# First-layer input written by ScalarE in bank layout, with new orders of gate, ranks, solves and tiles

### Which function is being tuned?

```python
# delta-rule attention: q, k, v (4, 8, 768, 48), beta (4, 8, 768)
for t in range(S):
    y[:, :, t] = einsum('bhd,bhde->bhe', q[:, :, t], state)
    v_old = einsum('bhde,bhd->bhe', state, kt)
    state = state + bt * einsum('bhd,bhe->bhde', kt, vt - v_old)      # kt normalised
x = y.transpose(0, 2, 1, 3).reshape(3072, 384)
h = x @ w_in                                   # (384, 2048)
x = maximum(0.01 * h, h) @ w_out               # (2048, 384)
# one expert of 8 for each token
logits = x @ w_gate; e_idx = argmax(logits); gate_w = softmax(logits)[e_idx]
out = gate_w * sigmoid(x @ w_output_gate)[e_idx] * (relu(x @ w1[e_idx]) @ w2[e_idx])
```

### Which lines change?

The 384 channels are now laid out as the output banks are. Rows 0 to 47 and 64 to 111 of the three contraction blocks hold the first three heads of either half, written there by ScalarE out of PSUM; rows 48 to 63 and 112 to 127 hold a third each of the fourth head, brought by six transfers for each half group. The rows of `w_in` are loaded in the same arrangement by twelve transfers. The list of the order changes: gates go to the end of their group, ranks come alone, the subtraction `ks` comes before `inverse`, the filler before the solves is longer, and one diagonal-score block is cut in two. The scatter's last row but one goes last, and only it waits for the last addition. The mark of an expert tile has a semaphore of its own, and the next tile is transposed before the mark is taken.

```diff
-XT_PARTS = [(h, lo, hi) for h in range(H) for lo, hi in ...
+FILL = D // KD
+XT_PARTS = [(a, k) for k in range(KD) for a in range(2)]
-TILE_DMAS = 16 * (NB + 1)
+TILE_DMAS = 16 * NB
-FIRST_MOVES = 5
+FIRST_MOVES = 3
...
     else:
-        mlp(2.6)
-        out.append(("gate", g - 1, 0))
         mlp(3.9)
         out.append(("rank", g - 1, 0))
-        mlp(5.2 if g == 1 else 2.6)
+        mlp(6.5)
     if g + 1 < NG:
+        out.append(("ks", g + 1, 0))
         out.append(("inverse", g + 1, 0))
-        out.append(("ks", g + 1, 0))
-        mlp(2.6)
+        mlp(2.6 if g == 0 else 5.2)
...
                 out.append(("diag", g + 2, 0))
+                mlp(2.0)
+                out.append(("diag", g + 2, 1))
                 out.append(("norms", g + 2, 0))
...
-    if g == NG - 1:
+    if g + 1 < NG:
+        right_done = PIECES - LEFT_ONLY * HB
+        out.extend(("mlp", g, i) for i in range(n, right_done + HB))
+        out.append(("gate", g, 0))
+        n = right_done + HB
+    else:
...
 def move_y(eng, g, half, parts):
-            for h, lo, hi in parts:
...
+            for a, k in parts:
+                dst = xt[a * HI + D:(a + 1) * HI, (2 * g + half) % 3, k, :].rearrange("p (b t) -> p b t", b=2)
+                eng.dma_start(dst, y3[a * HI + k * FILL:a * HI + (k + 1) * FILL, 2 * half:2 * half + 2, :]).then_inc(xt_loaded[half], 16)
...
+            def load_win():
                 for i in range(2 * KD):
+                    k, a = divmod(i, 2)
                     if i >= 2:
+                        wait(win_loaded[i % 2], 32 * (i // 2))
+                    sp.dma_start(win[a * HI:a * HI + D, k, :], w_in[(a * PAIRS + k) * D:(a * PAIRS + k + 1) * D, :]).then_inc(win_loaded[i % 2], 16)
+                    at = (a * PAIRS + KD) * D + k * FILL
+                    sp.dma_start(win[a * HI + D:(a + 1) * HI, k, :], w_in[at:at + FILL, :]).then_inc(win_loaded[i % 2], 16)
...
 def scatter_rows(i):
-                pool.wait_ge(x2_added, ADDED * (2 * g + hi // 2))
+                pool.wait_ge(x2_added, ADDED * (2 * g + hi // 2) - 1)
                 pool.sem_inc(pool_passed, 1)
-                for s in range(lo, hi):
+                for s in [*range(lo, hi - 2), hi - 1, hi - 2]:
+                    if s == hi - 2:
+                        pool.wait_ge(x2_added, ADDED * (2 * g + hi // 2))
+                        pool.sem_inc(pool_passed, 1)
...
 def copy_y(g, half):
-                act.copy(yt[0:PW, half * RH:(half + 1) * RH, :].rearrange("p (b r) t -> p b (r t)", b=2),
-                         att[0:PW, 2 * half:2 * half + 2, :]).then_inc(y_copied, 1)
+                banks = att[0:PW, 2 * half:2 * half + 2, :]
+                act.copy(xt[0:PW, (2 * g + half) % 3, :, :].rearrange("p k (b t) -> p b k t", b=2),
+                         banks[:, :, 0:KD * P].rearrange("p b (k t) -> p b k t", k=KD))
+                act.copy(y3[0:PW, 2 * half:2 * half + 2, :], banks[:, :, KD * P:]).then_inc(y_copied, 1)
...
 # VectorE, expert tiles
                     dve.wait_ge(h2_mm, i * 2 + 1)
                     dve.tensor_scalar(h2[:, 0:NF2 // 2, :], ..., ALU.max).then_inc(relu_lo, 1)
+                    dve.wait_ge(h2_mm, i * 2 + 2)
+                    dve.wait_ge(tile_loaded, i * TILE_DMAS + 2 * TILE_DMAS)
+                    turn_tile()
                     dve.wait_ge(mark_copied, i + 2)
                     dve.wait_ge(y_free, i + 1)
                     dve.tensor_copy(token[:, :], mark[:, 1:2])
                     dve.tensor_copy(weight[:, :], mark[:, 0:1]).then_inc(mark_taken, 1)
-                    dve.wait_ge(h2_mm, i * 2 + 2)
-                    dve.wait_ge(tile_loaded, i * TILE_DMAS + 2 * TILE_DMAS)
-                    turn_tile()
                     dve.wait_ge(mark_taken, i + 1)
+                    dve.wait_ge(mark_loaded, i * 16 + 32)
                     dve.tensor_copy(mark[:, :], xmark).then_inc(mark_copied, 1)
...
 def diag_scores(g, pieces):
-                for r in range(R):
+                for r in range(pieces[0] * RH, pieces[-1] * RH + RH):
...
 def ranks(i):
+                if i < NG - 1:
+                    pe.wait_ge(x2_added, ADDED * 2 * (g + 1))
```

More of the change, by code:

```diff
@@ L70 @@
 PLAN = 11
-XT_PARTS = [(h, lo, hi) for h in range(H) for lo, hi in
-            ([(h * D, (h + 1) * D)] if h * D // P == ((h + 1) * D - 1) // P
-             else [(h * D, ((h + 1) * D) // P * P), (((h + 1) * D) // P * P, (h + 1) * D)])]
+FILL = D // KD
+XT_PARTS = [(a, k) for k in range(KD) for a in range(2)]
 XT_DMAS = 16 * len(XT_PARTS)
-TILE_DMAS = 16 * (NB + 1)
+TILE_DMAS = 16 * NB
 EXPERT_DMAS = 16 * (NB + 1)
-FIRST_MOVES = 5
+FIRST_MOVES = 3
 KT_DMAS = 16 * (1 + 4 * NB)
@@ L192, in build @@
         yt = views["yt"].rearrange("p (r t) -> p r t", r=R)
+        y3 = views["yt"][:, 0:B * P].rearrange("p (b t) -> p b t", b=B)
         win_all = sb("win", [P, KD * F1])
@@ L292, in build @@
         w_loaded = [sem(f"w_loaded{i}") for i in range(NE)]
-        tile_loaded = sem("tile_loaded"); xt2_ready = sem("xt2_ready")
+        tile_loaded = sem("tile_loaded"); mark_loaded = sem("mark_loaded"); xt2_ready = sem("xt2_ready")
         h2_mm = sem("h2_mm"); relu_lo = sem("relu_lo"); relu_hi = sem("relu_hi")
@@ L361, in load_tile @@
                               slots[first, q * QW:(q + 1) * QW].rearrange("(t j) c -> j t c", t=NB)).then_inc(tile_loaded, 16)
-            eng.dma_start(xmark, slots[first, MARKS:ROW]).then_inc(tile_loaded, 16)
+            eng.dma_start(xmark, slots[first, MARKS:ROW]).then_inc(mark_loaded, 16)
         def experts_tiles(eng, e):
@@ L395, in wait @@
                 sp.sem_inc(passed, 1)
-            def load_halves(dst, src, loaded):
+            def load_win():
                 for i in range(2 * KD):
-                    k, f = i // 2, slice(i % 2 * F1 // 2, (i % 2 + 1) * F1 // 2)
+                    k, a = divmod(i, 2)
                     if i >= 2:
-                        wait(loaded[i % 2], 16 * (i // 2))
-                    sp.dma_start(dst[:, k, f], src[k * P:(k + 1) * P, f]).then_inc(loaded[i % 2], 16)
+                        wait(win_loaded[i % 2], 32 * (i // 2))
+                    sp.dma_start(win[a * HI:a * HI + D, k, :], w_in[(a * PAIRS + k) * D:(a * PAIRS + k + 1) * D, :]).then_inc(win_loaded[i % 2], 16)
+                    at = (a * PAIRS + KD) * D + k * FILL
+                    sp.dma_start(win[a * HI + D:(a + 1) * HI, k, :], w_in[at:at + FILL, :]).then_inc(win_loaded[i % 2], 16)
             def load_wout(i):
@@ L429, in _ @@
             load_kt(1)
-            load_halves(win, w_in, win_loaded)
+            load_win()
             move_y(sp, 0, 0, XT_PARTS[:FIRST_MOVES])
@@ L472, in _ @@
             sp.wait_ge(tile_loaded, begin * TILE_DMAS + TILE_DMAS)
+            sp.wait_ge(mark_loaded, begin * 16 + 16)
             sp.sem_inc(passed, 1)
@@ L959, in _ @@
             turn_tile()
+            dve.wait_ge(mark_loaded, 16)
             dve.tensor_copy(mark[:, :], xmark).then_inc(mark_copied, 1)
@@ L982, in _, with diag_scores @@
         def _(pe):
-            def diag_scores(g):
-                if g == 0:
+            def diag_scores(g, pieces):
+                if 0 not in pieces:
+                    pass
+                elif g == 0:
                     pe.wait_ge(kt_loaded, 32)
@@ L999, in diag_scores @@
                             ins = pe.matmul(banks[q * BS:(q + 1) * BS, a, r * BS:(r + 1) * BS], block, block, start=True, stop=True)
-                ins.then_inc(diag_mm, 1)
-                diagonals[0] = g + 1
+                if pieces[-1] == 1:
+                    ins.then_inc(diag_mm, 1)
+                    diagonals[0] = g + 1
             pair_done, diagonals, scored = [0], [0], [0]
@@ L1198, in _ @@
                 pe.matmul(hp[:, 1, 0:DM], ones[:, :], padrows[:, 0:DM], start=True, stop=True)
-            diag_scores(0)
+            diag_scores(0, (0, 1))
             pe.wait_ge(perm_ready, 1)
@@ L1227, in _ @@
             outputs(0)
-            diag_scores(1)
+            diag_scores(1, (0, 1))
             for i in range(2):
-                pe.wait_ge(win_loaded[i], 16 * KD)
+                pe.wait_ge(win_loaded[i], 32 * KD)
             for g in range(NG):
@@ L1240, in _ @@
                     elif kind == "diag":
-                        diag_scores(gg)
+                        diag_scores(gg, (n,))
                     elif kind == "out":
```

### Where does the old version spend its time?

One profiled execution on the slowest core, in us unless ns is written; L12 is line 12 of the kernel. 1 busy time (PEld: TensorE's weight loads), 2 busy tenths in 40 slices (PEclk: granted clock), 3 DMA queues, 4 the chain that ended last, 5 costly groups with the idle time before them and its releaser, 6 DMA issues.

```text
span 1067.3 us, 24099 instructions
## 1 busy us (share of the span) xinstructions
PE 1020.0 (96%) x10052; PEld 895.0 (84%) x10052; DVE 480.5 (45%) x1093; ACT 192.5 (18%) x338; POOL 321.3 (30%) x436
## 2 busy tenths in 40 slices
PE   7689998999998999999999999999899999999995
PEld 6478988989988899989998999999577887878784
DVE  6736464385475647483748433635121212212121
ACT  4512121121411242122412111211000000000000
POOL 1468702840088007810594000100322210101010
PEclk8769998999999999999999999999999999999998
DMA  6813211420501150023100059005367451111110
GB/s 154 205 30 75 61 32 31 91 59 4 116 5 25 39 104 17 2 62 57 34 1 33 2 142 243 32 1 134 100 166 190 118 138 42 31 37 37 37 37 11
DMA packets 82170, 73.02 MB, mean 68 GB/s; under 512 B 43823, under 2 KB 70545, under 8 KB 82048
## 3 DMA queue, kind: packets, MB, share of 16 engines
q1 hardware_dynamic: 74512, 47.63, 20.4%
q0 software_dynamic: 7104, 23.90, 7.3%
q10 hardware_dynamic: 464, 0.20, 0.1%
HBM read 55.40 MB, written 12.09 MB: 63 GB/s over the span
## 4 chain that ended last, share of the span: by engine, by line
PE 81%; DVE 6%; POOL 5%; DMA 4%; issue 3%; ACT 1%; SPq 0%; POOLq 0%; DVEq 0%
PE x2p L1152 20%; PE hp L1122 18%; PE x2p L1266 13%; PE hp L1275 13%; PE att L1075 4%; PE att L1066 3%; PE att L1009 2%; PE att L1091 2%; PE att L1086 2%; DMA late<-in_w_out 2%; POOL arena L320 2%; POOL arena L324 2%; DMA out<-arena,token 2%; PE hp L1009 1%; DVE late L805 1%
## 5 line engine op out<-in xcount | busy, mean ns | idle before, releaser
L1122 PE MATMUL hp<-xt,win 128*128 128x256 f32 x1152 | 260.6, 384 | 1.6 <-DVE arena L721 1.6
L1122 PEld LDWEIGHTS hp<-xt,win 128*128 128x128 f32 x1152 | 217.7, 191 | 31.3 <-issue 1.7
L1152 PE MATMUL x2p<-wb,late 128*128 128x200 f32 x1344 | 236.2, 335 | 0.6 <-DVE late L805 0.6
L1152 PEld LDWEIGHTS x2p<-wb,late 128*128 128x128 f32 x1344 | 226.7, 190 | 3.4 <-DVE late L805 0.9
L1266 PEld LDWEIGHTS x2p<-arena 128*128 128x128 f32 x1152 | 133.9, 194 | 11.6 <-DVE arena L955 5.7
L1266 PE MATMUL x2p<-arena 128*128 128x128 f32 x1152 | 134.3, 277 | 4.3 <-DVE arena L955 4.3
L1275 PE MATMUL hp<-arena 128*128 128x384 f32 x384 | 127.8, 486 | 0.0
L608 ACT COPY late<-hp 128x512 f32<-128x512 f32 x96 | 56.2, 585 | 302.9 <-PE hp L1122 302.9
L1275 PEld LDWEIGHTS hp<-arena 128*128 128x128 f32 x384 | 71.1, 190 | 44.5
L805 DVE SCALAR_TENSOR_TENSOR late<-late 128x512 f32<-128x512 f32 x96 | 71.3, 743 | 78.9 <-ACT late L608 78.5
L565 POOL DMA_INDIRECT out<-arena,token x28 | 27.9, 998 | 248.5 <-DVE arena L978 248.5
(11 more groups left out here) (165 smaller groups left out, 942.0 us busy)
## 6 DMA issues: line engine op xcount, KB each, us to landing
arena<-slots SPq DMA_DIRECT2D x116, 48.0 KB, 1.8
arena<-in_qt SPq DMA_DIRECT2D x12, 384.0 KB, 6.4
arena<-in_w SPq DMA_DIRECT2D x12, 384.0 KB, 15.4
arena<-in_w SPq DMA_DIRECT2D x3, 1536.0 KB, 20.4
arena<-in_w POOLq DMA_DIRECT2D x12, 384.0 KB, 6.2
arena<-in_w POOLq DMA_DIRECT2D x3, 1536.0 KB, 12.6
xt<-arena SPq DMA_DIRECT2D x69, 48.0 KB, 2.0
late<-in_w_out SPq DMA_DIRECT2D x4, 768.0 KB, 8.6
```

The costliest lines, as they stand in the source:

```text
L1122: ins = pe.matmul(hp[:, m % 2, j * PAIR_T:(j + 1) * PAIR_T], win[:, k, f * P:(f + 1) * P], xt[:, (2 * g + pair) % 3, k, :], start=(k == 0) ...
L1152: ins = pe.matmul(x2p[:, (NPR * pr + i) % 2, 0:HALF_N], held, wb[:, i, m, :], start=(m == 0), stop=(m == HB - 1))
```

### How fast was the old version?

| | before |
|---|---|
| profiled execution | 1069.02 us |
| its span | 1067.3 us |
| mean granted TensorE clock | 0.971 |
| TensorE busy | 1020.0 us (96%) |
| VectorE busy | 480.5 us (45%) |
| ScalarE busy | 192.5 us (18%) |
| GpSimd busy | 321.3 us (30%) |
| transfers of first-layer input from SyncE | 2.0 us to landing |

### What did the forecast say?

TensorE was taken as the bound, busy 1020.0 of 1067.3 us. Gains of 3.3, 4.0, 1.0, 1.2 and 1.0 us sum to 10.5, less a little, so 9: 1060.6 us, 8 in 10 between 1056 and 1066.5.

### What happened to the run time?

Change in run time: -0.62%.

The changed kernel takes 1063.45 us (median of 4 runs, 1062.6 to 1064.22), against 1069.88 us for the kernel before beside it: ratio 0.9938, 95% interval 0.992 to 0.9955. It is 6.4 us faster; 9 us were forecast.

The account below looks back on a forecast made before the run.

Parts of the forecast that it names:

- The named transfers buy little: First-layer input: VectorE's transposition, not the input's transfer, releases the first big product; its 1.6 us wait stays.
- twelve transfers of the weights cost nothing unless they land after 78.7 us: Start: input weights arriving some us after 78.7 us, with late first-layer evictions, would give about 1074 us; slower 0.06.
- The split of the scores: Diagonal scores of group 2: second-layer work between them removes most of 2.06 us issue and 2.66 us slow product; 3.3 us.
- The solves and ranks: Solves' 4.6 us wait on the subtraction, counted 4.0 us; ranks' 1.8 us wait on the gate, counted 1.0 us.
- the gate as VectorE's new burden: Group's end: VectorE's gate delays the next group's activations, giving a little of the 10.5 us back.
- The tail: Before and in the experts: one scatter ahead of the last addition, about 1.2 us; expert tiles' transposition wait, 1.0 us.
- The scatters' term: Before the pads: one of two scatters, 0.97 us and its gap, goes out before the last addition; about 1.2 us.
- The tiles' term: Expert tiles wait 5.1 us for transposition; 4.1 is the first load and stays but for the mark's transfer; 1.0 us.
- The 1.5 us that the prediction then took off: Taken from the 10.5 us sum, leaving 9: second ScalarE copy and VectorE's gate delaying the next group's activations.

### Why was the prediction nearly right, and where it was not?

The forecast was 1060.6 us, within 1056 to 1066.5; 1063.45 us came out. Its direction and the account of what pays stood, one term was missing, and the terms of the sum were off in both directions.

**The main cause.** The kernel got faster because TensorE waits less between its products, and runs fewer of them at its lower clock, by the new orders: 2.9 us in group 0, 3.8 us in groups 1 to 4, 2.0 us between the last product and the first expert product and 1.5 us in the experts, 10.3 us in all. The start took 4.1 us of that back: the first big product began at 82.82 us, not 78.73. Runs that undid one part alone show the tail's 3.5 us and the start's loss in the time itself; the parts of group 0 and of groups 1 to 4 are seen in the traces, and the times of the runs that undid them do not tell them from nothing (1.4 us and -0.7 us by the ratios).

**"The named transfers buy little": right.** With the new layout and its six transfers for each half group alone in the old kernel the time was 1071.58 us, ratio 1.001 (0.9992 to 1.0027). What releases the first big product is VectorE's transposition, 1.6 us of wait in both kernels.

**The step that failed: twelve transfers of the weights cost nothing unless they land after 78.7 us.** They landed at about 61 us, in time, and still cost 4.1 us, by way of TensorE. While they run the transfer engines are full (a share of 1.00 to 1.10 at 48 to 52 us), and TensorE stops for 2.72 us inside a solve, two products into it. Twelve transfers put into the old kernel alone made the same stop at the same place, 2.26 us, and 1074.09 us, ratio 1.0031 (1.0008 to 1.0054). Six full-width transfers in the changed kernel removed it, and the time fell to 1058.34 us. From that solve's first product to the first big product the changed kernel needed 34.5 us and the old one 28.4: 3.7 us more in the solve with the stop, 1.9 in the solves behind it, 0.5 in the outputs and what follows. It had been 2.0 us ahead at that solve, which leaves 4.1. The lower clock is only part of the 1.9: it was 0.50 from 52 to 74 us, but also from 54 to 68 us in the old kernel.

What TensorE waits for there is its program, by the traces of five kernels with twelve transfers. A 16 KB transfer of the queue that the profile names `instruction`, and that goes in step with TensorE's products, runs at the stop. TensorE went on 1.60 to 1.73 us after the end of that transfer in all five, though the stops last from 1.49 to 3.27 us. It took 1.56 to 1.67 us with twelve transfers and 0.93 to 0.94 us in the three kernels with six, where it ended before that solve began. Why it also starts later with twelve is not shown, and no run varied these transfers by themselves. The Trainium skill, "Runtime: NRT & Kernel Launch", section "Instruction fetch mechanics", says that an engine's program comes in blocks by a transfer queue of its own, and calls the cost mostly hidden; here 1.5 to 3.3 us were not.

Why twelve are slower than six is seen in part in what moved between 41 and 55 us: in the old kernel 2.13 MB at 92.4% of the engines with twelve, 3.20 MB at 70.1% with six. The Trainium skill, "SBUF — State Buffer", sections "Door 1: The DMA port swizzle" and "Can I just issue two DMAs to hit both halves?", says that a transfer into partitions 0 to 63 alone, or 64 to 127 alone, reaches half of the ports, and that two of them do not add up. The rows agree with the direction, each new transfer lying within one half; but the packets grew from 4 KB to 8 KB as well, and no run here varied the partitions by themselves.

**The split of the scores, 3.3 us forecast: right.** Group 0 gained 2.9 us. With the scores in one piece again the stall (2.29 us) and the long state product (6.00 us against 4.4) returned, and group 0 took 4.0 us longer. The product is long because the granted clock is 0.50 behind the stall and 1.00 without it. The stall has the same mark as the stop above, at transfer engines that stand almost idle (a share of 0.04 or less): TensorE goes on 1.31 us after the end of an `instruction` transfer in the old kernel, and 1.37 us with the scores in one piece again.

**The solves and ranks, 5.0 us forecast: 3.8.** Both waits went, but the longer filler made a new one. It moves the norms' work of the next group into the first layer, where VectorE must also activate each piece, so that VectorE falls behind and the second-layer products wait 1.5 us in each of three groups, 4.4 us. The changed kernel's chain there:

```profile
291.20 1.97 DVE arena L757
...
297.68 2.88 DVE late L817
...
301.01 2.77 DVE late L815
...
311.13 3.99 PE x2p L1167 x22
```

L757 transposes the scores of the next group; in the old kernel that was done at 286.70 us, ahead of the first activation there (290.82 us). L817 and L815 belong to the activation of a piece and else take 0.42 and 0.69 us; GpSimd's operations of 3.27 and 2.60 us run across them (297.01 and 300.63 us). The old kernel met both collisions too, with 2.87 and 2.84 us, but 2.1 us earlier, and TensorE waited 0.6 us behind them. The Trainium skill, "SBUF — State Buffer", section "Who interferes with whom", says that a VectorE operation with two SBUF inputs and a GpSimd operation that reads SBUF shut each other out; the trace agrees, with 2.87 us for what takes 0.42. The prediction had named the gate as VectorE's new burden. With the solves' order and filler put back and the gate left at the group's end, the wait shrank to 0.6 us, so it was not the gate; and it grows with the filler, from none at 11.7 us of pieces ahead of the solves to 0.6 us at 14.3 and 1.5 us at 15.6. The kernel with that order and filler put back took 1063.86 us: the solves' part is worth 1.8 us in the chain and nothing clear in the time.

**The tail, 2.2 us forecast: too small.** It gave 3.5 us in the two traces, and the time rose to 1068.08 us with the tail's order undone, 4.1 us by the ratios. The scatters' term, 1.2 us, was about right: the pads go 1.0 us sooner behind the last product, because the first scatter no longer waits for the last addition; both still run ahead of the pads. The tiles' term, 1.0 us, was the small one. From the first pads to the first expert product 0.9 us went (8.1 us in place of 9.0), and in the later tiles 1.5 us, where two restarts behind the output's scatter are gone: 1.0 us of waits, and 0.5 us of slower products behind them (5.62 us for 48 against 5.36).

That the forecast sum of 10.5 us comes so near the 10.3 us won is in part luck: solves and ranks gave 1.2 us less than counted and the tail 1.3 us more. The 1.5 us that the prediction then took off, for the second ScalarE copy and the gate, were not found as such; what took something back was the filler and the start.

### What carries over to other kernels?

A load that lands long before it is needed can still cost: look at what the other engines do while it runs, at the `instruction` queue's transfers beside a stop that the profile calls "issue", and compare bytes moved per busy share of the transfer engines before and after. When a layout cuts a load into pieces over part of the partitions, time the load's new pattern by itself, in the old kernel. A longer filler that removes one engine's wait shifts another engine's work against its deadline; read the waits of the next stage before counting the gain.

### What was not expected of the hardware?

While twelve weight transfers kept the transfer engines full, TensorE stopped at one place of its program, for 1.49 to 3.27 us in the profiles of all five kernels with them; with six, in three kernels, it did not stop there. Each time it went on 1.60 to 1.73 us after a 16 KB `instruction` transfer had ended. The first big product started at 82.2 to 84.4 us in those five profiles and at 72.9, 76.4 and 78.7 us in the three with six, so the 4.1 us, taken against the latest of the three, may be on the low side. How far the starts scatter by chance is open. The clock does not part the two kinds: it stood at 0.50 for most of the solves in the old kernel too, and came back to 1.00 from 56 us, and stayed there through the solves, only in the changed kernel with six.
